# Interleaving score matmuls and transposes of two attention units on TensorE

### What is the reference?

```python
# q, k, v: [2, 8, 768, 64]
q_assign = argmax(einsum('bhsd,hcd->bhsc', q_n, c_n), -1)      # q_n, k_n, c_n: normalised
k_assign = argmax(einsum('bhsd,hcd->bhsc', k_n, c_n), -1)
mask = q_assign[:, :, :, None] == k_assign[:, :, None, :]
scores = scale * matmul(q, k.transpose(0, 1, 3, 2))
scores = where(mask, scores, -1e9)
attn = exp(scores - max(scores, -1))
attn = attn / (sum(attn, -1) + 1e-9)
attn_out = matmul(attn, v)
# then: (sigmoid(conv(x)) * (x @ w_val)) @ w_out, and the experts: relu(x @ w1[e]) @ w2[e]
```

### What was edited?

Within one turn of the loop, the four score matmuls of unit u and the six transposes of unit u-2 are issued alternately: score, transpose, score, transpose, score, transpose, score, transpose, transpose, transpose. The instructions, their operands, the waits and the signals are the same ones. The waits on `prob_ready` and `left_copied` now stand between the first score and the first transpose; the signal `s_ready` follows the fourth score, so it comes after three transposes.

```diff
-            def scores(u):
+            def begin_scores(u):
                 n, a, t = u // UNITS, u % UNITS // T, u % T
-                r = n % 2
                 if t == 0:
                     pe.wait_ge(hot_in[a], 32 * (n + 1))
                 wait_past(pe, s_read, u - 1)
-                for g in range(2):
-                    bank = s_bank(u)[:, g, 0:HALF]
+
+            def score(u, g, k):
+                n, a, t = u // UNITS, u % UNITS // T, u % T
+                r = n % 2
+                bank = s_bank(u)[:, g, 0:HALF]
+                if k == 0:
                     pe.matmul(bank, qA[r][a][0:D + BLK, cols(t)], kA[r][a][0:D + BLK, half(g)], start=True, stop=False)
+                else:
                     mm = pe.matmul(bank, qB[r][a][:, cols(t)], kB[r][a][:, half(g)], start=False, stop=True)
-                mm.then_inc(s_ready, 1)
-
-            def turn(u):
-                pe.wait_ge(prob_ready, u + 1)
-                for g, copied in enumerate((left_copied, right_copied)):
+                    if g == 1:
+                        mm.then_inc(s_ready, 1)
+
+            def turn(u, j):
+                g, copied = ((0, left_copied), (1, right_copied))[j // 3]
+                if j == 0:
+                    pe.wait_ge(prob_ready, u + 1)
+                if j % 3 == 0:
                     wait_past(pe, copied, u)
-                    for j in range(3):
-                        mm = pe.transpose(misc[:, g, cols(j)], prob[u % KEPT][:, cols(3 * g + j)], ident[:, :])
+                mm = pe.transpose(misc[:, g, cols(j % 3)], prob[u % KEPT][:, cols(j)], ident[:, :])
+                if j % 3 == 2:
                     mm.then_inc(turned, 1)
...
                 if u < ALL_UNITS:
-                    scores(u)
-                if 0 <= u - TURN_LAG < ALL_UNITS:
-                    turn(u - TURN_LAG)
+                    begin_scores(u)
+                for j in range(T):
+                    if u < ALL_UNITS and j < 4:
+                        score(u, j // 2, j % 2)
+                    if 0 <= u - TURN_LAG < ALL_UNITS:
+                        turn(u - TURN_LAG, j)
                 if u >= VALUES_LAG:
                     times_v(u - VALUES_LAG)
```

### What did one profiled run look like?

The page is one execution under the profiler, slowest core; times in us unless marked ns, Lnnn a source line. Parts: engine busy times, 40 slices in busy tenths (PEclk is TensorE's granted clock), DMA queues, the critical chain, the costliest instruction groups (busy, mean ns, idle before and its releaser), DMA issues.

```text
span 631.0 us, 11216 instructions
## 1 busy us (share of the span) xinstructions
PE 589.5 (93%) x4080; PEld 516.5 (82%) x4081; DVE 352.5 (56%) x651; ACT 265.6 (42%) x360; POOL 133.0 (21%) x135
## 2 busy tenths in 40 slices
PE   3599999999999999999899999199999999999995
PEld 1599999999999999999555444089999899999994
DVE  6545657566656656555599252036455764466641
ACT  2445555656555555555333231033333533344330
POOL 2943333344444440000000007000100001000010
PEclk9999999999999999999899999689999999999998
DMA  8714151414122201710491007811538245638451
GB/s 326 251 30 164 28 176 26 176 26 148 46 72 114 47 6 26 231 63 1 129 318 38 0 3 237 245 34 33 193 140 274 71 156 178 220 130 281 158 171 44
DMA packets 44672, 79.04 MB, mean 125 GB/s; under 512 B 17076, under 2 KB 17112, under 8 KB 44633
## 3 DMA queue, kind: packets, MB, share of 16 engines
q1 hardware_dynamic: 39800, 67.48, 33.2%
q0 software_dynamic: 2240, 6.31, 2.7%
q10 hardware_dynamic: 2592, 4.74, 2.3%
HBM read 63.52 MB, written 12.88 MB: 121 GB/s over the span
## 4 chain that ended last, share of the span: by engine, by line
PE 92%; DMA 3%; DVE 2%; issue 1%; ACT 0%; POOL 0%; SPq 0%; POOLq 0%; ACTq 0%
PE pv L754 20%; PE sq L888 19%; PE misc L733 10%; PE pv L900 5%; PE pv L901 5%; PE pv L905 5%; PE sq L807 4%; PE sq L820 3%; PE st L807 3%; PE st L724 3%; PE sq L724 3%; PE sq L725 3%; PE st L725 3%; PE st L820 3%; PE misc L878 1%; DMA kk<-in_kkT 1%
## 5 line engine op out<-in xcount | busy, mean ns | idle before, releaser
L754 PE MATMUL pv<-v_tok,probT 128*128 128x65 f32 x1152 | 139.2, 271 | 0.0
L754 PEld LDWEIGHTS pv<-v_tok,probT 128*128 128x128 f32 x1152 | 136.1, 192 | 0.0
L888 PEld LDWEIGHTS sq<-rowsT,w_sb 128*128 128x128 f32 x1024 | 118.9, 195 | 2.6 <-DVE rowsT L1143 1.3
L888 PE MATMUL sq<-rowsT,w_sb 128*128 128x128 f32 x1024 | 119.2, 278 | 0.9 <-DVE rowsT L1143 0.9
L566 ACT ACTIVATE prob<-prob,row_min 128x768 f32<-128x768 f32 x96 | 89.8, 936 | 21.7 <-DVE prob L995 21.7
L561 ACT ACTIVATE probT<-misc 128x384 f32<-128x384 f32 x96 | 47.1, 491 | 88.1 <-PE misc L733 87.3
L995 DVE TENSOR_SCALAR_CACHE_REDUCE prob<-st 128x768 f32<-128x768 f32 x48 | 46.0, 957 | 59.7 <-PE st L725 59.6
L733 PE MATMUL misc<-ident,prob 128*128 128x128 f32 x576 | 79.1, 274 | 0.0
L1069 DVE TENSOR_TENSOR w_lo<-w_in,w_hi 128x1024 fp32r<-128x1024 f32 x64 | 74.1, 1220 | 3.3 <-ACT w_hi L620 3.1
L995 DVE TENSOR_SCALAR_CACHE_REDUCE prob<-sq 128x768 f32<-128x768 f32 x48 | 46.0, 958 | 51.3 <-PE sq L725 51.3
L651 ACT ACTIVATE hidden_hi<-sq 128x512 fp32r<-128x512 f32 x32 | 19.1, 598 | 130.9 <-PE sq L888 130.9
(11 more groups left out here) (162 smaller groups left out, 728.3 us busy)
## 6 DMA issues: line engine op xcount, KB each, us to landing
w_in<-in_w SPq DMA_DIRECT2D x32, 512.0 KB, 4.8
w_sb<-in_w SPq DMA_DIRECT2D x32, 512.0 KB, 3.5
qk<-in_qkT SPq DMA_DIRECT2D x8, 768.0 KB, 4.6
qq<-in_qqT SPq DMA_DIRECT2D x8, 768.0 KB, 5.8
kk<-in_kkT SPq DMA_DIRECT2D x8, 768.0 KB, 7.2
scattered<-blank SPq DMA_DIRECT2D x21, 257.0 KB, 7.5
rows_in<-scattered ACTq DMA_DIRECT2D x18, 257.0 KB, 3.8
v_tok<-in_v SPq DMA_DIRECT2D x16, 192.0 KB, 3.4
```

The lines of the kernel that those rows point to most:

```text
L754: mm = pe.matmul(pv[:, a, t * VW:(t + 1) * VW], probT[u % KEPT_TURNED][:, cols(j)], v_tok[r][:, a, j, :], start=(j == 0), stop=(j == T - 1 ...
L888: mm = pe.matmul(banks[f // 4][:, (f % 4) * P:(f % 4 + 1) * P], w1_sb[r][:, c, f * P:(f + 1) * P], rowsT[:, c, :], start=(c == 0), stop=(c ...
```

### How fast was the old version?

| | |
|---|---|
| time, median of 3 | 633.33 us (633.25 to 633.92) |
| the profiled execution, its own time / its span | 632.67 us / 631.0 us |
| granted TensorE clock, mean of the span | 0.981 |
| busy in the span: PE / PEld / DVE / ACT / POOL | 589.5 / 516.5 / 352.5 / 265.6 / 133.0 us |
| chain of waits: PE / DMA / DVE | 92% / 3% / 2% |
| of that, scores (lines 724 and 725, both banks) | 12% |
| transposes of prob (line 733) / products with v (line 754) | 10% / 20% |

### What was predicted before the run?

TensorE, busy throughout at the full granted clock, was taken to set the attention stage's pace. Hidden and newly exposed loads summed to 0 and the last score's delay fell into slack, giving 633.3 us, range 630.5 to 636.0.

### What happened to the run time?

The edit hardly moved the run time (+0.34%).

The changed kernel took 634.92 us (median of 8 executions, 634.08 to 636.85); the kernel before, timed beside it, took 633.29 us (631.44 to 633.92). The ratio is 1.0034, with a 95% interval of 1.002 to 1.0048: slower by 1.3 to 3.0 us. The profiled execution took 634.59 us, with a span of 632.9 us at a mean granted clock of 0.980, beside 631.0 us and 0.981 before.

The account below looks back on a forecast made before the run.

Parts of the forecast that it names:

- the sum, zero: Attention stage, TensorE: a transpose's load newly hidden under a score, a score's load newly exposed under a transpose; net 0.
- A matmul's slot follows from what is streaming: Scores and transposes of a turn: slots long under a score, short under a transpose; 1.37 us before, same ten slots after.
- strongest way to slower: Three added crossings from transpose to score per turn cost 0.01 us each: 2.9 us, so 636.2 us; chance of slower 0.20.
- The delay of the last score falls into VectorE's slack: Last score comes three transposes, 0.33 us, later; VectorE's 1.55 us idle before its cap of the scores absorbs it.

### Why was the prediction wrong?

The forecast was no change, 633.3 us; the kernel became slower by 0.34%, to 634.92 us. The range of 630.5 to 636.0 held it, but the sum, zero, lacked two terms: about 0.8 us from every turn together, and 0.54 us in the one turn in which the pipeline fills.

**The main cause that the traces show is a price of 9 ns in every turn, 0.8 us in all, and beside it a wait at the start.** The every-turn part is the same wherever the new order runs: 270.84 and 270.86 us from the first to the last products with v, against 270.04 and 270.02 in the old order. The wait made the third turn 3.10 us long in both traces that alternate there, against 2.56 in both that don't. The times agree with this without proving it. With the new order only from the fifth turn on, the kernel took 633.98 us, and with it only in the first four turns 633.79 us, against 633.23 us before: 0.75 and 0.56 us, of which neither alone is clear of noise, and 1.31 of the 1.63 us between the medians.

**A matmul's slot follows from what is streaming, so the new order adds nothing: this step failed, by 9 ns a turn.** The forecast took the crossing from transpose to score as 0.11 us and a transpose among its like as 0.108, and called them equal. The traces are finer than their two digits when many records are averaged: a plain turn, one that holds nothing but scores, transposes and products, is 2.707 us in the old order and 2.716 in the new, three added crossings of 3 ns each. Over 91 turns that is 0.8 us. The forecast had priced this very case as its strongest way to slower, at 10 ns a crossing and 2.9 us in all: the place was right and the size three times too large.

The likely reason is that a score's load sets the slot where the stream ahead of it is shorter than the load. Loads of products, which have 128 columns like a score's, stand 0.112 us apart (eleven distances between twelve loads, (1.42 - 0.19) / 11), the loads of transposes in a row 0.109 us in the median, so 3 ns would stick out at each added crossing. A score and the transpose behind it took 0.290 us together in the new order (medians of 0.135 and 0.155 us between loads), where the old one had 0.178 and 0.109. The forecast could have seen the 0.112 us: its 0.107 for a product divides by twelve, and so averages eleven such distances with one of 0.05 us ahead of a transpose.

The Trainium skill, "TensorE: Matmul & The Clock Gate", section "LDWEIGHTS (loading the stationary operand)", has a load take its number of columns over 1.2 GHz; for 128 columns that gives an estimate of 107 ns. The 0.112 us here is close to it.

A fixed price for changing kinds is out as a general rule: scores alternating with products, in place of standing apart, changed a plain turn by 1 ns (2.654 to 2.655 us). That the 3 ns are the load's excess itself is argued from these sizes and not isolated: shortening the transposes by bf16 raised the price of alternating to 220 ns a turn, but there the transposes' own loads lay bare as well.

**The delay of the last score falls into VectorE's slack: right in the long run, and asked of the wrong place.** VectorE's idle time ahead of its cap, the pass that clips a unit's scores, was 1.57 us after the change and 1.55 before. What the order did change is which instruction stands behind a wait at the start. The first transpose needs ScalarE's first exponential; in the old order four scores were issued ahead of it and filled that time, in the new order one. The transpose started 0.95 us after that score, where the next one started 0.47 us after its own, and three scores that had been free came after the wait. The forecast looked for slack in a turn in the middle of the stage and never at the turn where the pipeline fills; it put this term at nothing.

How much of that reaches the end is less certain, because TensorE then ran at half its later pace (scores 0.32 us apart in place of 0.18). If the full pace had come at the same moment in both, a delay of 0.54 us at half pace would cost about 0.3 us (an estimate, 0.54 x 0.18 / 0.32). In the traces the first product came 6.80, 7.30, 8.02 and 8.51 us after the first score, the first two in the old order; the full pace came at 28.89, 29.87, 30.89 and 31.85 us of the span. So part of the 0.72 us between the kernel before and the changed one is the later full pace. Whether the order delays it isn't shown: in other kernels that don't alternate scores with transposes it came anywhere from 27.47 to 31.85 us.

**What stays open.** After the attention stage TensorE pauses for about 2.4 us, and the granted clock then was at half for 3.4 us before the change and for 6.8 after. Up to the 17th matmul of the projection that follows, this stretch took 12.90 and 14.48 us. Over the eight kernels traced it took 12.9 to 13.2 us with the short half-clock time and 14.1 to 14.5 with the long one, and either order stands in both groups. The rest of the profiled execution gave 1.27 us back, with 3.4 us less at half clock in a later pause. The mean granted clock of the executions speaks against the clock as the cause: it was 0.979 to 0.981 in the eight of the changed kernel, and 0.978 to 0.981 in 33 of 34 of the old order timed in later series. At equal values of 0.979, 0.980 and 0.981 the changed kernel took 2.6, 2.1 and 2.3 us longer, on two to fourteen executions each. That is more than the two terms make up, and what the rest is stays open; this mean says nothing of the start, where the clock isn't recorded.

### What carries over to other kernels?

Reordering matmuls on a busy TensorE gained here only where it put a short load behind a stream that had left a longer load bare; count the neighbours, stream against the next load, for the whole turn before expecting anything. Moving a waiting instruction forward in an in-order queue is free only if its wait is over by then in every turn, the first ones included. And starts read to 0.01 us left room for 2.9 us over 96 turns: average a repeated distance over many turns first.

### What did the runs show of the hardware?

- A granted clock of 1.00 can be no reading at all. Scores of 384 columns stood 0.32 us apart at 24 to 29 us, which is the lower level, 1.2 GHz, and 0.18 later, while the windows view prints 1.00 in both stretches: the trace's record of the clock begins only with the step to full, at 29.87 us in the kernel before. The start of the record and the doubling of the pace fall together in every trace here.
- The first step to full can come very late on a busy TensorE. Where bf16 transposes alternated with scores it came at 80.20 us, with turns of 5.01 us in place of 2.67 until then, though TensorE was busy for all of 30 to 60 us; where they stood apart it came at 27.47 us.
- A bf16 transpose's load didn't overlap the score ahead of it (0.34 us from the score's load to it), while an fp32 transpose's did (0.18 us).
- The crossing from a product with v to a transpose saves about 53 ns: with transposes at the head of the turn, a plain turn fell from 2.707 to 2.654 us and the kernel from 632.89 to 630.6 us. The next load follows a product's by 0.058 us if it is a transpose's and by 0.112 if it is a score's, so a transpose's load seems to take about half as long at most.
